# Two MLP blocks behind a chunked attention: the first block's output gets the factor and the summand, and attention and weight preparation move to fixed places

### Which function is being tuned?

```
for each chunk c of 32 positions (batch 4, 8 heads, 768 positions, head size 64):
    keys   = 8 memory keys + positions from 16 before the chunk to 8 after it
    a      = softmax(0.125 * q_c @ keys^T)          # denominator + 1e-9
    out_c  = a @ values
x  = heads side by side                             # 3072 x 512
y  = (s * relu(x @ w_in)**2 + b) @ w_out            # first MLP, d_ff 2048
z  = (silu(y @ w_gate) * (y @ w_val)) @ w_out2      # second MLP, d_ff 1536, the output
```

### What does the change do?

- The tiles of the first MLP are no longer multiplied by `s` and increased by `b`. Each finished output tile is multiplied by `s` and gets `b` times the column sum of `w_out` on ACT; POOL adds up the weights, and four small matmuls sum over the partitions.
- Tile 2 of each step has its relu and square made by one DVE operation instead of two of ACT.
- In the attention of pass 0, the heads of the second side come first; DVE takes the outputs off PSUM, POOL forms the sums of x by k tile, the high and low parts are made by k tile, and four products (7, 1, 6, 5) are issued among or behind the pairs instead of two. The transposed probabilities have their own place in `h`.
- In passes 0 and 1 the pairs of heads start at listed places and their parts stand at other distances. ACT's tiles and parts of x, and the weight units, have listed places.
- A unit has two places for its high part, and the low part overwrites the raw weights; stores are counted for each place. Loads of the second MLP's weights wait for their own units alone.
- The small operations with the constants -SCALE and EPS are tensor-tensor operations with a column of constants.

```diff
-UNIT_PLACES1 = [1, 3, 7, 9]
-UNIT_PLACES2 = [3, 7, 11]
+UNIT_PLACES1 = [0, 4, 9, 11]
+EARLY_PAIRS = 6
+FIRST_PAIRS = [4, 5, 6, 7, 0, 1, 2, 3]
-FIRST_ORDER = [1, 2, 6, 7, 5, 4, 3]
+FIRST_ORDER = [7, 1, 6, 5, 3, 2, 4]
-SCORES_AT = [9 + 12 * i for i in range(PAIRS_OF_PASS)]
-EXP_AFTER, SUM_AFTER, T_AFTER, O_AFTER = 3, 5, 8, 10
+TILES_AT = {4: 0, 8: 1, 10: 2, 12: 3}
+SCORES_AT = [[16, 28, 40, 52, 64, 76, 88, 100], [10, 23, 36, 49, 61, 74, 87, 100]]
+EXP_AFTER, SUM_AFTER, T_AFTER, PT_AFTER, O_AFTER, TAKE_AFTER = 2, 6, 9, 8, 11, 10
+SQUARES_ON_ACT = [1, 3]
+UNITS2_AT = [12 + 24 * i // 4 for i in range(18)] + [137 + 21 * i // 4 for i in range(18)]
+HIGH_AFTER, STORE_AFTER = 1, 3
...
             def tile(n, at):
...
-                nc.scalar.activation(to, to if at else in1_ps[0], ACT.Relu).then_inc(relu_ready, 1)
-                act.wait_ge(relu_ready, 4 * n + at + 1)
-                nc.scalar.activation(to, to, ACT.Square).then_inc(square_ready, 1)
-                act.wait_ge(square_ready, 4 * n + at + 1)
-                nc.scalar.activation(to, to, ACT.Identity, bias=sb_col[:, 1:2], scale=sb_col[:, 0:1]).then_inc(g_ready, 1)
-                act.wait_ge(g_ready, 4 * n + at + 1)
+                    nc.scalar.activation(to, in1_ps[0], ACT.Relu).then_inc(relu_ready, 1)
+                    act.wait_ge(relu_ready, n + 1)
+                    nc.scalar.activation(to, to, ACT.Square).then_inc(square_ready, 1)
+                    act.wait_ge(square_ready, n + 1)
+                elif at in SQUARES_ON_ACT:
...
+                    nc.scalar.activation(to, to, ACT.Relu).then_inc(late_relu_ready, 1)
+                    act.wait_ge(late_relu_ready, done)
+                    nc.scalar.activation(to, to, ACT.Square).then_inc(act_square_ready, 1)
+                    act.wait_ge(act_square_ready, done)
+                else:
+                    act.wait_ge(late_square_ready, square_count(n, at))
...
+            def scale_y(j, i):
+
+                to = acc[:, i // NT, i % NT, :]
+                act.wait_ge(out1_added, NY * (NP1 * (j + 1) - 1) + i + 1)
+                act.wait_ge(y_bias_ready, 1)
+                nc.scalar.activation(to, to, ACT.Identity, bias=y_bias[:, i % NT:i % NT + 1],
+                                     scale=sb_col[:, 0:1]).then_inc(y_scaled, 1)
...
+            def bias_product():
...
+                for d in range(DK):
+                    last = nc.tensor.matmul(att_ps[:, 1, d:d + 1], w_sum[:, d * P:(d + 1) * P], constants[:, 2:3],
+                                            start=True, stop=True)
+                last.then_inc(bias_product_ready, 1)
...
+            def tile_square(n, at):
+
+                if at in SQUARES_ON_ACT:
+                    return
...
+                nc.vector.scalar_tensor_tensor(to, to, 0.0, to, ALU.max, ALU.mult).then_inc(late_square_ready, 1)
...
             def shift(a):
                 dve.wait_ge(max_ready, a + 1)
-                nc.vector.tensor_scalar(row_max[:, a % 4, :], row_max[:, a % 4, :], -SCALE, None,
+                nc.vector.tensor_tensor(row_max[:, a % 3, :], row_max[:, a % 3, :],
+                                        constants[:, 0:1].to_broadcast([P, 2 * NPACK]),
                                         ALU.mult).then_inc(shift_ready, 1)
...
-                nc.vector.tensor_scalar(row_sum[:, a % 2, :], row_sum[:, a % 2, :], EPS, None,
+                nc.vector.tensor_tensor(row_sum[:, a % 2, :], row_sum[:, a % 2, :],
+                                        constants[:, 1:2].to_broadcast([P, 2 * NPACK]),
                                         ALU.add).then_inc(sum_ready, 1)
...
             def unit_high(u):
-                act.wait_ge(unit_in[u % 2], 16 * (u // 2 + 1))
+                wait_unit_in(act, u)
                 act.wait_ge(unit_summed, unit_sums(u))
-                if u >= NU1:
-                    act.wait_ge(unit_lo_ready, u)
-                    act.wait_ge(unit_hi_stored, 16 * (u - NU1))
-                else:
...
+                if u >= NU1 + 2:
+
+                    act.wait_ge(unit_lo_ready, u - 1)
+                    act.wait_ge(unit_hi_stored[u % 2], stored_count(u - 2))
...
+            for a in range(4):
+                first_outputs(a)
+                first_transposes(a + 1)
+                first_scores(a + 4)
+            first_outputs(4)
+            first_transposes(5)
+            first_outputs(5)
+            first_transposes(6)
+            first_product(7, [0])
+            first_outputs(6)
+            first_transposes(7)
+            first_product(7, [1])
+            first_product(1, [0, 1])
+            first_outputs(7)
+            first_product(6, [0, 1])
+            first_product(5, [0, 1])
```

More of the change, by code:

```diff
@@ L394, in store_out @@
                 sp.dma_start(out_v[j + i // NT * PASSES, i % NT], acc[:, i // NT, i % NT, :]).then_inc(out_stored, 16)
-            for a in range(4):
+            for a in range(3):
                 first_qk(a)
             first_v_load(0)
+            first_qk(3)
             first_v_load(1)
@@ L401, in _ @@
             first_v_load(2)
+            first_qk(5)
             load_unit(0)
-            first_qk(5)
+            first_qk(6)
             first_v_load(3)
+            first_qk(7)
+            first_v_load(4)
             load_unit(1)
[L406 to L409, removed]
+            first_v_load(5)
+            load_unit(2)
+            for a in (6, 7):
                 first_v_load(a)
-            sp.dma_start(sb_col[:, :], s_b).then_inc(sb_in, 16)
+            load_unit(3)
+            for u in (4, 5):
+                load_unit(u)
             sp.dma_start(mask[:, 0:SK], mask_in[:, 0:SK]).then_inc(mask_in_sem[0], 16)
             load_qk(PAIRS_OF_PASS)
-            unit = NU1
+            load_unit(6)
             for n in range(NSTEP1):
                 j, p = n // NP1, n % NP1
-                outs, units = 0, 0
-                for at, what in enumerate(STEP1):
+                outs = 0
+                for at, what in enumerate(STEP1_SECOND if n == 1 else STEP1):
                     a = pair_at(j, PLACES * p + at, 1)
@@ L427, in _ @@
                     if j == 0:
[L428 to L431, removed]
+                        if at == 1:
                             store_in1(p)
[L433 to L436, removed]
+                        unit = unit1_at(n, at)
+                        if unit is not None and unit + 1 < NU1:
+                            load_unit(unit + 1)
+                        if at == 4 and p:
+                            store_out1(p - 1)
                     else:
@@ L555, in late_x_low @@
                 last.then_inc(late_xp_ready, 1)
-            for a in range(4):
+            for a in range(EARLY_PAIRS):
                 first_normalise(a)
[L559 to L565, removed]
+                if a == 3:
+                    unit_form(0)
+            unit_low(0)
+            for k in range(2):
+                first_t(7, k)
+            unit_form(1)
+            first_t(6, 0)
+            unit_low(1)
+            first_t(6, 1)
+            for k in range(2):
+                first_t(5, k)
+            unit_form(2)
+            for k in range(2):
+                first_t(4, k)
+            unit_form(3)
+            unit_low(2)
+            unit_low(3)
+            for u in (4, 5):
+                unit_low(u)
+            sum_weights(0)
             for n in range(NSTEP1):
                 j, p = n // NP1, n % NP1
[L568 to L572, removed]
                 if NP1 - 1 <= n < NSTEP1 - 1:
@@ L576, in _ @@
                     load_out1(n)
-                if j == 0:
-                    for u in range(2 + 4 * n, min(6 + 4 * n, NU1)):
-                        make_unit(u)
-                else:
-                    for _ in range(UNIT_QUOTA[n - NP1]):
-                        make_unit(unit)
-                        unit += 1
+                if j and p == 0:
+                    for q in ORDER[4:]:
+                        late_x_low(j, q)
                 if n == NSTEP1 - 1:
                     load_parts(0, 0)
-                if p == NP1 - 1:
-                    late_x_low(j + 1, ORDER[4])
+                for at in range(PLACES):
+                    if j < PASSES - 1 and p == NP1 - 1 and at == X_SUMS_AT:
+                        x_sums(j + 1)
+                    if n >= NSTEP1 - 5 and n < NSTEP1 - 1 and at == 0:
+                        x_sum(PASSES, n - NSTEP1 + 5)
+                    if j == 0:
+                        if unit1_at(n, at) is not None:
+                            make_unit(unit1_at(n, at))
+                    elif unit_at(n, at) is not None:
+                        make_unit(unit_at(n, at))
             for n in range(NSTEP):
@@ L601, in _ @@
                     x_sums(j + PASSES + 1)
-                if step == NP2 - 1 and j + 1 < PASSES:
-                    late_x_low(j + PASSES + 1, ORDER[4])
         @block.tensor
@@ L657, in first_scores, with product @@
```

(111 more changed lines are left out.)

472 lines of the change are left out of this document (265 added, 207 removed).

### What did one profiled run look like?

One profiled execution on the slowest core, in us unless ns is written; L12 is line 12 of the kernel. 1 busy time (PEld: TensorE's weight loads), 2 busy tenths in 40 slices (PEclk: granted clock), 3 DMA queues, 4 the chain that ended last, 5 costly groups with the idle time before them and its releaser, 6 DMA issues.

```text
span 1273.2 us, 17457 instructions
## 1 busy us (share of the span) xinstructions
PE 1157.1 (91%) x6296; PEld 936.1 (74%) x6296; DVE 751.4 (59%) x1076; ACT 556.3 (44%) x942; POOL 424.2 (33%) x432
## 2 busy tenths in 40 slices
PE   7648799889879988978999899999999999999999
PEld 5437677667667766756888688888778888788887
DVE  3466575656566655544556556666656666656655
ACT  5556566555756665646566512113312123221121
POOL 2353334364423334532445424111442111411121
PEclk8778999999899999988999899999999999999999
DMA  9334465535956682696774474444564443744432
GB/s 278 113 95 163 157 244 186 178 139 202 359 194 237 233 283 75 218 343 223 287 248 177 157 264 172 178 172 156 198 232 150 159 173 114 260 161 149 150 149 99
DMA packets 53651, 245.91 MB, mean 193 GB/s; under 512 B 6080, under 2 KB 6464, under 8 KB 40512
## 3 DMA queue, kind: packets, MB, share of 16 engines
q0 software_dynamic: 12384, 131.08, 28.6%
q1 hardware_dynamic: 40896, 113.46, 25.5%
q10 hardware_dynamic: 288, 0.26, 0.1%
HBM read 180.81 MB, written 63.96 MB: 192 GB/s over the span
## 4 chain that ended last, share of the span: by engine, by line
PE 48%; DMA 4%; DVE 2%; issue 2%; ACT 1%; POOL 1%; ACTq 0%; DVEq 0%; POOLq 0%
PE ps L664 10%; PE ps L666 9%; PE ps L667 9%; PE ps L746 5%; PE ps L745 5%; PE ps L744 5%; PE ps L707 2%; PE ps L708 2%; DMA w_parts<-w_in_scratch 2%; PE ps L709 2%; DMA w_in_scratch<-unit_parts_sb 2%; DMA out<-acc 1%; ACT xp_hi L888 0%; POOL xp_lo L553 0%; DVE xp_lo L1111 0%
## 5 line engine op out<-in xcount | busy, mean ns | idle before, releaser
L664 PE MATMUL ps<-xp_hi,w_parts 128*128 128x512 f32 x840 | 335.7, 400 | 28.1 <-issue 10.3
L666 PE MATMUL ps<-xp_lo,w_parts 128*128 128x512 f32 x840 | 331.2, 394 | 0.0
L667 PE MATMUL ps<-xp_hi,w_parts 128*128 128x512 f32 x840 | 330.6, 394 | 0.0
L664 PEld LDWEIGHTS ps<-xp_hi,w_parts 128*128 128x128 f32 x840 | 160.3, 191 | 69.4 <-issue 24.0
L1135 DVE TENSOR_TENSOR acc<-ps,acc 128x512 f32<-128x512 f32 x168 | 114.8, 687 | 120.2 <-PE ps L709 119.8
L667 PEld LDWEIGHTS ps<-xp_hi,w_parts 128*128 128x128 f32 x840 | 160.2, 191 | 34.2
L666 PEld LDWEIGHTS ps<-xp_lo,w_parts 128*128 128x128 f32 x840 | 160.3, 191 | 32.4
L707 PE MATMUL ps<-m_hi,wo 128*128 128x512 f32 x384 | 158.2, 412 | 21.9 <-DVE acc L1135 15.9
L708 PE MATMUL ps<-m_lo,wo 128*128 128x512 f32 x384 | 153.9, 401 | 0.0
L709 PE MATMUL ps<-m_hi,wo 128*128 128x512 f32 x384 | 153.7, 400 | 0.0
L528 POOL TENSOR_TENSOR units<-unit_parts_sb,units 128x512 f32<-128x512 f32 x54 | 69.7, 1293 | 225.0 <-ACT units L1000 224.2
(11 more groups left out here) (87 smaller groups left out, 1645.3 us busy)
## 6 DMA issues: line engine op xcount, KB each, us to landing
w_parts<-w_in_scratch POOLq DMA_DIRECT2D x52, 1792.0 KB, 8.6
wo<-w_out_scratch POOLq DMA_DIRECT2D x34, 1024.0 KB, 5.4
w_in_scratch<-unit_parts_sb SPq DMA_DIRECT2D x48, 448.0 KB, 3.1
units<-w SPq DMA_DIRECT2D x68, 256.0 KB, 4.0
w_in_scratch<-w_parts SPq DMA_DIRECT2D x8, 1792.0 KB, 7.1
w_out_scratch<-wo SPq DMA_DIRECT2D x8, 1024.0 KB, 7.0
k_sb<-k_t SPq DMA_DIRECT2D x16, 384.0 KB, 5.3
t_all<-v_t SPq DMA_DIRECT2D x16, 384.0 KB, 4.5
```

The source lines that it names most:

```text
L664: nc.tensor.matmul(bank, hi, xp_hi[q][:, k, :], start=(k == 0 and not adds), stop=False, skip_group_check=True)
L666: nc.tensor.matmul(bank, hi, xp_lo[q][:, k, :], start=False, stop=False, skip_group_check=True)
L667: last = nc.tensor.matmul(bank, lo, xp_hi[q][:, k, :], start=False, stop=(k == 1), skip_group_check=True)
```

### How fast was the old version?

| | us |
|---|---|
| median of 3 runs | 1283.6 (1279.5 to 1289.64) |
| profiled execution | 1274.94, its span 1273.2 |
| PE busy | 1157.1 (91%) |
| DVE busy | 751.4 (59%) |
| ACT busy | 556.3 (44%) |
| POOL busy | 424.2 (33%) |

### Did it help?

Run time went down by 8.0%.

| | before | after |
|---|---|---|
| median, us | 1281.57 (1279.5 to 1289.64, 4 runs) | 1180.55 (1177.55 to 1183.38, 4 runs) |
| ratio to before | | 0.9201 (0.915 to 0.9251) |
| profiled execution, its span | 1274.94, 1273.2 | 1183.38, 1181.5 |
| PE busy, mean granted clock | 1157.1, 0.965 | 1134.9, 0.987 |
| PE idle in the span (span less busy) | 116.1 | 46.6 |

The kernel is 101 us faster by the medians and 91.7 us by the two spans. Of those 91.7 us, 69.5 are idle time of PE and 22.2 are busy time of practically the same matmuls (6296 and 6300 instructions).

The account below looks back on a forecast made before the run. The prediction took TensorE to set the time, with its idle time in the first MLP and the start. From 1283.6 us it took 35 (waits), 5 (other idle time), 10 (start) and 5 (clock), giving 1229; it predicted 1230, range 1200 to 1264.

Parts of the forecast that it names:

- the mechanism of the waits in the passes with attention: First MLP: attention steps come too early for their producers (17.8 and 16.5 us); DVE empties output banks late (15.1 us).
- What bounds the kernel: TensorE sets the time; the second MLP is all but full, while 60 to 500 us holds 68 idle us.
- 35 of those 49 us of waits go, and 5 more of the idle time outside them: First MLP: of TensorE's waits for copied probabilities, normalisation and output banks 35 us go, plus 5 us of other idle time.
- The clock, "about 5 us": Fewer gaps raise TensorE's granted clock, 0.93 between 60 and 250 us, which gives about 5 us.
- The start, "about 10 us": At the start DVE takes copies and x comes piece by piece, so eight pairs and first step close up: about 10 us.
- The small addition, "loses some 0.9 us for each of 16 pairs": On DVE: some 0.9 us less for each of 16 pairs, if the small addition costs what its neighbours do.
- The strongest way to a slower kernel: DVE's square and fixed places delay accumulations, banks run short, start gains nothing: about 1298 us; slower by over 1%: 0.05.

### Why was the prediction wrong?

The forecast was 1230 us, with 1200 to 1264 as its range and 0.86 for faster by over 1%; the change took the kernel from 1281.57 to 1180.55 us. The direction was right, and so was the mechanism of the waits in the passes with attention. Two terms of the sum were far too small, the start and the clock, and one part of the change, the new places of the weight units, had no term at all.

- **What bounds the kernel** was read rightly: TensorE sets the time, and nearly all the gaps that it gave back lie ahead of the last pass of the first MLP. The second MLP's stretch took 525.8 us before and 524.0 us after, and the last pass of the first MLP, which has no attention, 189.2 and 188.3 us. All but 2.7 of the 91.7 us between the two spans lie in the first two passes (63.9 us) and the start (25.1 us).
- **The main cause** is that queues in fixed order stood at things that were not ready, in the two passes with attention. TensorE's idle time there fell from 61.0 to 13.4 us, and three parts of the change are each needed for it. With only the distances between the parts of a pair of heads put back, the kernel takes 1207.61 us (27 us longer); with only ACT's factor, summand and square put back, 1212.33 us (32 us); with only the weight units back at their old, bunched places, 1203.22 us (23 us). By the ratios to the kernel before, with which each was run in turns, these are 27, 31 and 25 us. In the kernel before, the new distances alone give 28 us and leaving the factor and summand out gives 26 us.
- **The step "35 of those 49 us of waits go, and 5 more of the idle time outside them"** was right in its first half and too small in its second. It named TensorE's waits for the copied probabilities, for their normalisation and for an output bank. In the two passes with attention these fell from 49.4 to 13.2 us, by 36.2. The idle time fell by 47.6 us, so 11.4 us went outside those rows instead of 5. They are two rows that the prediction did not read, waits for ACT's copies of the first input product (5.7 us) and of the attention's outputs (5.5 us), which are no longer listed.
- **How the parts share it** was left open, as if they cured the same waits. They hardly do: distances, a lighter ACT and a new order of the start take 56 us off the old kernel together and 63 us singly. Put back one at a time in the changed kernel, the three parts named above sum to 82 us, more than the 63.9 us that the two passes gained. So no part has a share of its own; and since the places of the changed kernel were chosen for all parts together, a part put back may also cost something for no longer fitting them, which was not tested.
- **A part without a term: the units' places.** The prediction says nothing of them. The spread places, with the high part one place and the store three places behind the sums, are worth 23 us in the changed kernel. In the two passes with attention ACT stood 31.8 us at the high part of a unit in the kernel before, 44.5 us in the changed kernel with the old places, and 14.1 us in the changed kernel. TensorE's row of waits names only the accumulation on DVE that comes behind it. With a second buffer for a unit made alone, the old kernel stayed at a ratio of 1.0004 and ACT at 31.4 us. So the 23 us come from when the engines are sent to a unit. The new places were not run alone in the old kernel.
- **The clock, "about 5 us": a term that was too small.** TensorE's busy time in the two passes fell from 397.7 to 381.4 us, by 16.3 us, at practically equal counts (2561 and 2557 instructions), with the granted clock up from 0.96 to 0.99 and 1.00. An estimate from those clocks, some 200 busy us in each pass at 0.03 and 0.04 less, is 14 us.
- **The start, "about 10 us": the term that missed by most.** The first output tile came 25.1 us earlier; 19.7 of them are idle time of TensorE and 5.4 its busy time, at a granted clock of 0.91 instead of 0.79. In the old kernel POOL stood 15.9 us at the low part of the first weight unit, with the normalisation of the fifth pair of heads behind it. With only the order of the queues at the start changed, the first output tile came 8 us earlier and the kernel took 1273.84 us, 9 us less. The other 17 us come with the rest of the change to the start, above all the work that is moved to DVE and POOL and cut by k tile. Which of it does it was not tested, and stays open.
- **The sum** of the prediction's terms was 55 us. By the two spans it was 91.7: 15.1 more at the start, 11.3 more of the clock, 1.2 more of the named waits, 6.4 more of the idle time outside them, and 2.7 behind the two passes. The units' places are within these terms and not beside them. The medians lie 101 us apart, since the profiled execution of before was quicker than its median and that of after slower.
- **The small addition, "loses some 0.9 us for each of 16 pairs"**, gave no gain. This operation of DVE adds a constant to the row sums of a pair. Its mean fell by 0.63 us (1088 to 459 ns), but the one that scales the row maxima rose from 185 to 563 ns and the normalisation from 963 to 1298 ns, so a pair came out even on DVE. DVE's busy time in the two passes rose from 272.1 to 294.0 us, and TensorE's waits for it did not rise.
- **The strongest way to a slower kernel**, that the square on DVE would put accumulations later, did not happen: in the two passes the wait at the banks fell from 15.1 to 7.3 us. It does exist in part. With the new distances alone in the old kernel it rose to 25.8 us, and the kernel still gained 28 us.

### What carries over to other kernels?

In a kernel of fixed queues, a row of waits names the last link only. Follow it through the other engines' waits until an engine stands for something outside the chain. Here that was ACT at a weight unit. Spreading the units out, with their high part and store later, was worth 23 us, and a second buffer at the same places changed nothing. When TensorE has gaps, price the clock on its whole busy time in that stretch. Read every row of its waits and not only the largest three, and give each part of the change a term, even if it names no row. Price two remedies of the same row separately: the new distances gave 28 us alone and the lighter ACT 26, and with the new order of the start (9 alone) all three gave 56 of 63.

### What did the runs show of the hardware?

An operation of 128x8 on DVE can take twelve times its usual time. The timeline of the kernel before shows a long and a short case of the addition of EPS:

```profile
142.87 2.11 POOL L492 TENSOR_TENSOR w_parts<-units,w_parts 128x896 fp32r<-128x896 f32 x1 [2.38 <-ACT w_parts L878]
142.92 2.09 DVE L1096 TENSOR_SCALAR row_sum<-row_sum 128x8 f32<-128x8 f32 x1
...
190.31 0.17 DVE L1096 TENSOR_SCALAR row_sum<-row_sum 128x8 f32<-128x8 f32 x1
```

The long one began 0.05 us after an operation of POOL and ended with it, 2.09 us later; the short one, 0.17 us, met none. The Trainium skill says in "SBUF — State Buffer", section "Who interferes with whom", that VectorE and GpSimd share a pair of ports as an exclusive lock, and that when VectorE runs in a mode that uses both ports, which an operation with a constant (`tensor_scalar`) can enter, the one that starts second is blocked for the whole instruction of the other. The trace agrees, with 2.09 us against 0.17 us; the mode itself it does not show.

Writing the same addition as a tensor-tensor operation with a column of constants did not free it: in the changed kernel it took 166 ns at least, 167 in the median and 1515 at most, and the scaling of the row maxima, in the same form, up to 1911 ns. The normalisation (`t_all` times `row_inv`) reads twice from SBUF, and one in the changed kernel shows the same picture:

```profile
271.99 2.12 POOL L627 TENSOR_TENSOR units<-units,unit_parts_sb 128x896 fp32r<-128x896 f32 x1 [13.87 <-ACT unit_parts_sb L1095]
...
272.35 2.56 DVE L1358 TENSOR_TENSOR t_all<-t_all,row_inv 128x768 f32<-128x768 f32 x1
```

Its usual time is 0.96 us. It began 0.36 us behind POOL's operation and took 1.60 us more than that, about as long as POOL's still had to run (1.76 us). By the same section of the Trainium skill an operation of VectorE with two inputs in SBUF contends with GpSimd's reads. The trace agrees, with 2.56 us against 0.96 us. So do the means: the normalisation went from 963 to 1298 ns, while taking the scores from PSUM, with one input from SBUF, stayed at 956 ns (955 before). POOL was busy 197.4 of 394.8 us in the two passes after and 186.4 of 458.7 before. In the kernel before, the normalisation never took over 1035 ns; there the long additions stood just ahead of it. That the waits moved from the additions to it is argued from this, and was not run alone.
